# Expert attention: two couples' scores in a row, transpositions around the value products, exponentials ahead of evacuations

## What was changed

TensorE's list changes from one couple's scores and one couple's transposition in turn, with two couples' values after every second, to rounds: scores of k and k+1, transposition of k-2, values of k-4 and k-3, transposition of k-1. The first three couples after the first keep the old order. On ScalarE the exponentials of couple k, for k from 4 to 11, come before the evacuation of k-2, not behind it. The maxima have two buffers, and the maximum of couple k waits for the exponentials of k-2, where it waited for those of k-1.

```diff
-        neg_max = sb("neg_max", [P, 2], F32)
+        neg_max = sb("neg_max", [P, 2, 2], F32)
...
                 for k in range(COUPLES + 2):
-                    if k >= 2:
+                    if 2 <= k < 4 or k >= COUPLES:
                         couple_evacuate(b, k - 2)
                     if k < COUPLES:
                         couple_exp(b, k)
+                    if 4 <= k < COUPLES:
+                        couple_evacuate(b, k - 2)
...
             def couple_max(b, k):
                 dve.wait_ge(s_done, b * UNITS + 2 * (k + 1))
-                if k >= 1:
-                    dve.wait_ge(p_ready, b * UNITS + 2 * k)
+                if k >= 2:
+                    dve.wait_ge(p_ready, b * UNITS + 2 * (k - 1))
...
-                for k in range(1, COUPLES + 3):
+                for k in range(1, 4):
+                    couple_scores(b, k)
+                    if k >= 2:
+                        couple_transpose(b, k - 2)
+                for k in range(4, COUPLES + 4, 2):
                     if k < COUPLES:
                         couple_scores(b, k)
-                    if 0 <= k - 2 < COUPLES:
+                        couple_scores(b, k + 1)
+                    if k < COUPLES + 2:
                         couple_transpose(b, k - 2)
-                    if k == COUPLES + 2 and b + 1 < B:
+                    elif b + 1 < B:
                         local_scores(b + 1, 0)
-                    elif k == COUPLES + 2:
+                    else:
                         residual(0, 0)
-                    if k % 2 == 0 and k >= 4:
-                        couple_values(b, k - 4)
-                        couple_values(b, k - 3)
+                    couple_values(b, k - 4)
+                    couple_values(b, k - 3)
+                    if k < COUPLES + 2:
+                        couple_transpose(b, k - 1)
```

More of the change, by code:

```diff
@@ L492, in couple_exp @@
                     nc.scalar.activation(probs[:, k % 2, o:o + w], scores_of(u, 0, w), ACT.Exp,
-                                         bias=neg_max[:, u % 2:u % 2 + 1]).then_inc(p_ready, 1)
+                                         bias=neg_max[:, k % 2, u % 2:u % 2 + 1]).then_inc(p_ready, 1)
             def couple_evacuate(b, k):
@@ L720, in couple_max @@
                 dve.wait_ge(s_done, b * UNITS + 2 * (k + 1))
-                if k >= 1:
-                    dve.wait_ge(p_ready, b * UNITS + 2 * k)
+                if k >= 2:
+                    dve.wait_ge(p_ready, b * UNITS + 2 * (k - 1))
                 for u in (2 * k, 2 * k + 1):
                     w = P * key_blocks(tile_expert(u)[0])
-                    nc.vector.tensor_reduce(neg_max[:, u % 2:u % 2 + 1], scores_of(u, 0, w), AX.X, ALU.max,
+                    nc.vector.tensor_reduce(neg_max[:, k % 2, u % 2:u % 2 + 1], scores_of(u, 0, w), AX.X, ALU.max,
                                             negate=True).then_inc(neg_max_made, 1)
```

## The program it belongs to

```python
for e in range(E):                      # E = 4 experts, S = 768 tokens, Hd = 64, two batches
    q = x @ wq[e]; k = x @ wk[e]; v = x @ wv[e]
    scores = scale * (q @ k.transpose(0, 2, 1))
    scores = np.where(causal, -1000000000.0, scores)
    scores = scores - scores.max(-1, keepdims=True)
    a = np.exp(scores)
    a /= a.sum(-1, keepdims=True) + 1e-09
    ye = a @ v @ wo[e]
```

## Where the time went without the edit

| | |
|---|---|
| median of three runs | 456.2 us (455.53 to 456.41) |
| the profiled execution's own time | 455.04 us |
| its span in the profile | 453.2 us |
| TensorE busy | 433.0 us (96%) |
| VectorE busy | 188.4 us (42%) |
| ScalarE busy | 166.7 us (37%) |
| chain that ended last | TensorE 91%, VectorE 3%, ScalarE 2%, DMA 2% |

### One profiled run, no edit

One profiled execution on the slowest core, in us unless ns is written; L12 is line 12 of the kernel. 1 busy time (PEld: TensorE's weight loads), 2 busy tenths in 40 slices (PEclk: granted clock), 3 DMA queues, 4 the chain that ended last, 5 costly groups with the idle time before them and its releaser, 6 DMA issues.

```text
span 453.2 us, 8004 instructions
## 1 busy us (share of the span) xinstructions
PE 433.0 (96%) x3292; PEld 368.5 (81%) x3292; DVE 188.4 (42%) x417; ACT 166.7 (37%) x357; POOL 62.2 (14%) x63
## 2 busy tenths in 40 slices
PE   1999998999999998999999999999999999999996
PEld 1788986889889986989888888888888888888885
DVE  7687467784676365661541542210111111111110
ACT  1676146774874247870321322221111113111112
POOL 4386300000001402000533330000000000000000
PEclk9999999999999999999999999999999999999999
DMA  8995029602346044000232410002000002000002
GB/s 261 249 224 136 2 69 254 166 2 61 75 122 220 4 124 155 2 3 1 85 121 75 138 46 2 0 1 93 0 1 0 0 1 93 1 0 0 1 0 93
DMA packets 25348, 32.68 MB, mean 72 GB/s; under 512 B 14720, under 2 KB 14736, under 8 KB 25312
## 3 DMA queue, kind: packets, MB, share of 16 engines
q1 hardware_dynamic: 24656, 29.57, 22.7%
q0 software_dynamic: 656, 2.60, 2.1%
HBM read 25.87 MB, written 3.15 MB: 64 GB/s over the span
## 4 chain that ended last, share of the span: by engine, by line
PE 91%; DVE 3%; ACT 2%; DMA 2%; SPq 1%; issue 1%; ACTq 0%; DVEq 0%
PE ps L920 21%; PE ps L921 21%; PE ps L919 21%; PE ps L992 5%; PE ps L874 4%; PE ps L973 3%; PE ps L901 3%; PE ps L958 3%; PE ps L887 2%; PE ps L960 2%; PE ps L913 2%; DMA vT<-in_v_cols 1%; PE ps L1000 1%; SPq L298 1%; DVE neg_max L725 1%
## 5 line engine op out<-in xcount | busy, mean ns | idle before, releaser
L773 DVE SCALAR_TENSOR_TENSOR h_lo<-ps,h_hi 128x512 fp32r<-128x512 f32 x48 | 33.2, 691 | 140.5 <-ACT h_hi L531 139.8
L531 ACT ACTIVATE h_hi<-ps 128x512 fp32r<-128x512 f32 x48 | 28.8, 600 | 143.1 <-PE ps L921 142.8
L921 PE MATMUL ps<-h_hi,w2b_lo 128*128 128x512 f32 x156 | 61.4, 393 | 0.0
L920 PE MATMUL ps<-h_lo,w2b_hi 128*128 128x512 f32 x156 | 61.3, 393 | 0.0
L919 PE MATMUL ps<-h_hi,w2b_hi 128*128 128x512 f32 x156 | 60.7, 389 | 0.0
L920 PE MATMUL ps<-y_lo,wf_hi 128*128 128x512 f32 x96 | 38.1, 397 | 0.0
L919 PE MATMUL ps<-y_hi,wf_hi 128*128 128x512 f32 x96 | 38.0, 396 | 0.0
L921 PE MATMUL ps<-y_hi,wf_lo 128*128 128x512 f32 x96 | 38.0, 395 | 0.0
L874 PE MATMUL ps<-k_win,q_bd 128*128 128x120 f32 x192 | 27.7, 290 | 10.2 <-DVE k_win L621 9.9
L725 DVE TENSOR_REDUCE neg_max<-ps 128x1 f32<-128x768 f32 (+5 forms) x48 | 27.7, 619 | 19.3 <-PE ps L962 12.5
L920 PEld LDWEIGHTS ps<-h_lo,w2b_hi 128*128 128x128 f32 x156 | 29.3, 188 | 7.2
(11 more groups left out here) (134 smaller groups left out, 855.8 us busy)
## 6 DMA issues: line engine op xcount, KB each, us to landing
v_win<-in_v_rows SPq DMA_DIRECT2D x24, 195.0 KB, 3.5
stage<-in_w_up SPq DMA_DIRECT2D x8, 512.0 KB, 4.0
w_stage<-in_w_down SPq DMA_DIRECT2D x16, 256.0 KB, 4.2
kT<-in_k_cols SPq DMA_DIRECT2D x8, 400.0 KB, 5.5
q_bd<-in_q_tiles SPq DMA_DIRECT2D x48, 64.0 KB, 4.2
vT<-in_v_cols SPq DMA_DIRECT2D x8, 384.0 KB, 6.6
q_b<-q_a SPq DMA_DIRECT2D x16, 192.0 KB, 3.2
out_t<-out_sb SPq DMA_DIRECT2D x12, 256.0 KB, 2.0
```

What stands on the lines that cost most here:

```text
L531: nc.scalar.activation(h_hi[:, n % 2, :], bank(4 + n % 2), ACT.Relu).then_inc(h_hi_made, 1)
L773: nc.vector.scalar_tensor_tensor(h_lo[:, n % 2, :], bank(4 + n % 2), 0.0, h_hi[:, n % 2, :], ALU.max, ALU.subtract).then_inc(h_ready, 1)
L920: mm(out, w_hi, x_lo, start=False, stop=False, skip_group_check=True)
L921: return mm(out, w_lo, x_hi, start=False, stop=stop, skip_group_check=True)
```

## Measured

The edit cost 2.3% of the run time.

The changed kernel takes 467.14 us (median of 4 runs, 465.42 to 469.54) where the kernel before took 456.31 us (median of 4 beside it): a ratio of 1.0233, 95% interval 1.0184 to 1.0282. It is slower by about 10.8 us; the interval lies wholly above 1, though its lower end is a loss of under 2%. Its own runs spread more than those of before.

A forecast was written before the change was run, and what follows sets the result against it. TensorE was taken to bound the expert stage; waits at its start, in its rounds and at its end summed to about 4.1 us per batch, about 8 for two. Forecast 464.0 us, between 460.0 and 467.0, slower at 0.91.

The forecast's parts named there:

- TensorE's own work stays the same: Expert stage: the change removes no product, so TensorE's own work stays the same; only distances between producers and users move.
- The second scores of a round wait for exponentials that wait for the transposition just ahead, about 0.38 us: Rounds: scores of k+3 need exponentials of k+1, held by the transposition of k-1; about 0.38 us, three times per batch.
- The second transposition of a round waits for an evacuation that stands behind the exponentials, about 0.15 us: Rounds: 1.16 plus half of 1.00 us against 1.8 us of values; about 0.15 us in each of four rounds.
- At the start, scores of couple 5 wait for exponentials of couple 3, about 0.95 us: Stage start: those exponentials wait for an evacuation; 1.00 plus 1.16 against 1.14 us, about 0.95 us.
- At the end the transposition of couple 10 waits for exponentials of 11 and the evacuation of 9, 1.4 us more: Stage end: this wait grows by about 1.4 us beyond the 0.51 us before the change.
- The sum, about 4.1 us in a batch: Expert stage: 0.95 + 3 x 0.38 + 4 x 0.15 + 1.4, about 4.1 us per batch; two batches about 8.
- The way to the other side, shorter waits at the start through freed maxima: Stage start: freed maxima shorten waits (1.05 us before one score product), later rounds have slack; near 453.5 us; faster 0.05.

## Afterwards

### Why the prediction was right, and what its sum left out

The main cause: the new program order puts TensorE's products too close to the ScalarE results that they need, in an expert stage where TensorE had no idle time outside its start and end. (A couple is the pair of units that passes through the stage together, numbered 0 to 11 in a batch; a round of TensorE's new list is the work for two couples.) The changed kernel took 467.14 us against 456.31. With the products in the new order, but ScalarE's exponentials cut to half their columns (part of the computation left out) and its order at start and end of the stage repaired, it took 457.87 us, so nearly all of the loss is waiting and its consequences, not dearer products. From 2 x (1.0 to 1.1) us at the start, 4 x 0.59 us in the two rounds that follow in each batch, 2 x 2.0 us in the last round with the end, and 2 x 1.5 us at a lower clock the two traces add up to 11.6 us.

- *TensorE's own work stays the same.* Right, to about 0.25 us in a batch: with no wait left beyond those of before, the second batch's stage took 37.04 us in the new order and 36.79 in the old.
- *The second scores of a round wait for exponentials that wait for the transposition just ahead, about 0.38 us.* The mechanism and the size were right. The second scores start 1.55 us after the first, and 1.18 us after them where nothing is waited for: 0.37 us late (the profile's idle time, counted from the modelled end of the product before, is 0.24 to 0.30 us).
- *The second transposition of a round waits for an evacuation that stands behind the exponentials, about 0.15 us.* The trace shows 0.18 us, but the figures given for it do not lead there: 1.16 plus 0.50 us is less than the 1.8 us of values, so the size was partly luck. Behind the start of the values the trace has 0.17 us until the exponentials start, 1.05 until the evacuation does, 0.60 for its first part and 0.14 until the transposition: 1.96 us against 1.78. With both delays the round grew from 5.66 to 6.26 us; halving the exponentials removed both and brought it to 5.74 us.
- *At the start, scores of couple 5 wait for exponentials of couple 3, about 0.95 us.* The idle time is 0.77 us in the first batch and 0.63 in the second; the scores of couple 5 start 2.04 and 1.91 us after those of couple 4, and 1.09 us after them where nothing is waited for, so they come 0.95 and 0.82 us late. In the second batch the named cause holds: with these exponentials ahead of the evacuation the wait was gone. In the first batch the same edit left 0.77 us, since there a maximum on VectorE comes late.
- *At the end the transposition of couple 10 waits for exponentials of 11 and the evacuation of 9, 1.4 us more.* The wait went from 0.51 to 1.89 us, 1.38 more. With that evacuation alone put back, it was 0.51 us again and the kernel took 462.12 us.
- *The sum, about 4.1 us in a batch.* Without the lower clock the two stages grew by (11.58 - 3.08) / 2 = 4.25 us in a batch, of which about 0.25 us is the new order itself and not waiting; so the waits were sized well. What the sum left out, at nothing, is a term that stands behind the longest wait: TensorE's granted clock fell from 1.00 to 0.50 in both batches, and the stretch from the transposition of couple 10 to its values took 1.57 and 1.51 us more. With five idle products put into the wait, the clock stayed at 1.00 and those 3.1 us were gone from the trace, while the evacuation that is waited for came no earlier; that kernel took 465.21 us, 1.2 us above the predicted 464.0. The changed kernel's 467.14 us is 3.1 us above it and 0.14 above the upper bound of 467.0. That this gap equals the term is chance: the trace is of an execution of 467.79 us, and the medians with and without the drop differ by 1.9 us, with intervals that overlap.
- *The way to the other side, shorter waits at the start through freed maxima.* It did not come: the 1.05 us wait ahead of the scores of couple 4 is 1.05 and 1.06 us after the change. The exponentials of couple 2 that it waits for still wait for their maximum, 1.13 us, which stands behind two splittings of keys on VectorE (1.94 us). No run undid the two buffers of the maxima alone.

Neither half of the change pays alone. With ScalarE's order put back and TensorE's new order kept, rounds took 6.67 us, not 6.26, but the end was as before, and the kernel took 464.53 us. With the exponentials ahead of the evacuations everywhere but at the end it took 462.12 us: inside the rounds the move makes TensorE's new order cheaper, by 0.4 us a round in the traces, and at the end it costs (the intervals of these two times overlap). With TensorE's old order and ScalarE's new one, every second transposition came about 1.35 us late for want of its PSUM banks, and the kernel took 470.47 us. What moves a result earlier on ScalarE moves the other one later, and TensorE needs both within one round.

### What to carry to other kernels

When one engine is full and another one serves it in a loop, write down for each hand-over how much of the full engine's work lies between the product that starts it and the product that needs it, and compare this with the server's time; here 1.18 us of scores stood against 1.16 us of exponentials and some 0.4 us of hand-over (1.55 us in all). Count from start to start: the idle time in the profile's brackets was 0.1 to 0.2 us shorter than the delay. In this kernel reordering only shared out the same slack; whether a further buffer would have given more was not tried. Look first at the start and the end of the loop, where a round has less work to hide behind: here they cost 0.8 to 0.95 and 1.4 us, and a round 0.55. And a wait on TensorE can cost more than its length: here 1.89 us of idle time was followed by 1.5 us lost at the lower clock.

### What was not expected of the hardware

The granted clock of TensorE fell to 0.50, 1.2 GHz, behind one wait of 1.89 us in a stage in which it had otherwise been almost fully busy, and the cost at the lower clock, 1.5 us, was as large as the growth of the wait itself, 1.4 us. The Trainium skill, "TensorE: Matmul & The Clock Gate", Part 1, says of this clock that "the default state is throttled, and activity releases the throttle"; the trace agrees in that the clock was down after an idle stretch and back at 0.95 of full by the microsecond from 214 us on, while TensorE worked.

The drop is not fixed to the wait. In the first batch it came only after the wait: the transposition at 106.76 us still took 0.96 us, and the values behind it 2.79. A group of shorter waits (0.54, 1.05 and 0.64 us within about six microseconds) brought a drop in the second batch of the run with only the stage's end repaired, where the transpositions behind them took 1.70 us, and brought none in the same place in the run with five idle products in the last wait. Such drops go with the spread of the times: the changed kernel's four runs took 465.42, 466.49, 467.79 and 469.54 us at mean granted clocks of 0.996, 0.995, 0.993 and 0.989. What decides between a drop and none was not tried, and stays open.
